# A feed-forward layer's second product: activations as the stationary operand, output weights streamed in 512 columns

**Trace summary.** How to read it: one execution, slowest core, us unless ns; L and a number is a source line. 1 busy time by engine, 2 the same in 40 slices (tenths; PEclk the granted TensorE clock), 3 DMA queues, 4 the chain that set the end, 5 groups by cost and what they waited for, 6 DMA issues and landing times.

```text
span 659.6 us, 12301 instructions
## 1 busy us (share of the span) xinstructions
PE 651.3 (99%) x4028; PEld 640.3 (97%) x4028; DVE 408.1 (62%) x642; ACT 397.4 (60%) x740; POOL 401.8 (61%) x354
## 2 busy tenths in 40 slices
PE   8899999999999999999999999999999999999998
PEld 7799999999999999999999999999999999999997
DVE  8787888888887853878688767874433232223222
ACT  7888989888988887667465447764433222222220
POOL 6677797979788684989645455986344422222221
PEclk9999999999999999999999999999999999999999
DMA  6656766675576511312200001222212010001001
GB/s 179 184 154 179 192 181 180 179 213 169 160 188 173 149 44 43 83 65 80 49 0 0 0 16 49 81 65 64 65 65 65 17 48 0 0 0 48 1 1 48
DMA packets 35365, 57.32 MB, mean 87 GB/s; under 512 B 7467, under 2 KB 12662, under 8 KB 35318
## 3 DMA queue, kind: packets, MB, share of 16 engines
q1 hardware_dynamic: 35318, 56.72, 30.4%
HBM read 33.29 MB, written 2.40 MB: 54 GB/s over the span
## 4 chain that ended last, share of the span: by engine, by line
PE 93%; DMA 2%; DVE 2%; SPq 1%; ACT 1%; issue 1%; POOL 0%; DVEq 0%; ACTq 0%
PE pH L586 10%; PE py L601 10%; PE pH L585 10%; PE py L600 10%; PE py L602 10%; PE pH L587 10%; PE pm L500 6%; PE po L529 6%; PE ps L514 6%; PE po L530 5%; PE po L531 5%; PE ps L515 5%; DVE part_max L862 1%; SPq L327 1%; DMA k_pack<-kP 1%
## 5 line engine op out<-in xcount | busy, mean ns | idle before, releaser
L1140 POOL TENSOR_TENSOR gl<-fg,gh 128x384 fp32r<-128x384 f32 x96 | 97.3, 1013 | 162.0 <-ACT gh L794 158.5
L868 DVE TENSOR_REDUCE part_max<-pm 128x1 f32<-128x384 f32 x225 | 117.4, 549 | 29.6 <-PE pm L500 28.6
L971 DVE RECIPROCAL fr<-fd 128x384 f32<-128x384 f32 x48 | 122.5, 2552 | 19.2 <-ACT fd L779 18.2
L586 PE MATMUL pH<-xl,win_h 128*128 (+1 forms) x384 | 128.3, 334 | 0.0
L587 PE MATMUL pH<-xh,win_l 128*128 (+1 forms) x384 | 128.3, 334 | 0.0
L585 PE MATMUL pH<-xh,win_h 128*128 (+1 forms) x384 | 128.3, 334 | 0.0
L602 PE MATMUL py<-gh,wout_l 128*128 128x384 f32 x384 | 128.3, 334 | 0.0
L600 PE MATMUL py<-gh,wout_h 128*128 128x384 f32 x384 | 128.3, 334 | 0.0
L601 PE MATMUL py<-gl,wout_h 128*128 128x384 f32 x384 | 128.3, 334 | 0.0
L1073 POOL TENSOR_TENSOR pl<-p,ph 128x576 fp32r<-128x576 f32 x64 | 91.3, 1433 | 39.5 <-ACT p L703 39.5
L697 ACT ACTIVATE ph<-ps 128x576 fp32r<-128x576 f32 x144 | 93.6, 650 | 27.3 <-PE ps L515 23.7
(11 more groups left out here) (86 smaller groups left out, 1266.4 us busy)
## 6 DMA issues: line engine op xcount, KB each, us to landing
kh<-k_hi SPq DMA_DIRECT2D x58, 144.0 KB, 3.1
w_raw<-w_in SPq DMA_DIRECT2D x32, 256.0 KB, 2.7
w_raw<-w_out SPq DMA_DIRECT2D x32, 256.0 KB, 2.6
q_raw<-qT SPq DMA_DIRECT2D x16, 288.0 KB, 3.1
k_pack<-kP SPq DMA_DIRECT2D x16, 288.0 KB, 3.2
v_raw<-v SPq DMA_DIRECT2D x16, 288.0 KB, 3.6
kl<-k_pack SPq DMA_DIRECT2D x32, 144.0 KB, 2.4
q<-q SPq DMA_DIRECT2D x16, 144.0 KB, 2.5
```

The costliest lines, as they stand in the source:

```text
L586: pe.matmul(out, hi, xb, start=False, stop=False)
L868: dve.tensor_reduce(part_max[:, par, j:j + 1], pm[:, at % 2, 0:MC], AX.X, ALU.max).then_inc(m_read, 1)
L971: dve.reciprocal(fr[:, b, :], fd[:, b, :]).then_inc(r_ready, 1)
```

**Timings so far.**

| what | value |
|---|---|
| time, median of 3 runs | 661.08 us (660.76 to 661.43) |
| span of the profiled execution | 659.6 us |
| TensorE matmul (PE) busy | 651.3 us, 99% of the span, 4028 matmuls |
| DVE busy | 408.1 us, 62% |
| granted TensorE clock, mean | 1.000 of full speed |
| chain that ended last | PE 93%, DMA 2%, DVE 2% |
| output stores, issue to landing | 192 KB each, 1.9 us |
| w_out loads, issue to landing | 256 KB each, median 2.6 us |

**Reference program.**

```python
def _moe2_ref(x, w_in, w_out):
    h = x @ w_in
    g = np.where(h > 0.0, h, np.exp(np.minimum(h, 0.0)) - 1.0)
    return (g @ w_out).astype(np.float32)

def reference(...):
    ...                               # attention gives x, 1152 tokens (2 x 576) of 512 features
    x = _moe_ref(x=x, **moe_kwargs)   # first layer, h * tanh(softplus(h))
    return _moe2_ref(x=x, **moe2_kwargs)
```

**Change tried.** In the second layer the second product swaps its operands. Before, a block of w_out was loaded as the weights and 384 tokens of gh or gl were streamed: four banks of three matmuls of 384 columns in each unit. After, 128 tokens of gh or gl are loaded and all 512 columns of w_out are streamed: three banks of three matmuls of 512 columns. A bank now holds 128 tokens by 512 features. The end of a tile has three DVE copies of 512 columns and three stores of 256 KB, each one contiguous block of an output that is no longer transposed on the chip. The first layer is unchanged. At the start of the second layer, bank 0 is taken over one count of y_free later.

```diff
...
             gl = sf("gl", [P, 4, TT], F32R)
             py = pf("py", [P, 4, 512])
             pH = pf("pH", [P, 4, 512])
-        out_stage = [ft[:, d] for d in range(4)]
+        out_stage = [ft[:, :, :].rearrange("p a t -> p (a t)")[:, m * DM:m * DM + DM] for m in range(TM)]
 
 
         q_in, v_in = sem("q_in"), sem("v_in")
...
 
         def wait_y(eng, tile, d):
 
-            if d < KD - 1:
+            if tile >= NT and d < TM - 1:
+                eng.wait_ge(y_filled, (KD - 1) * NT + (TM - 1) * (tile - NT) + d + 1)
+            elif tile < NT and d < KD - 1:
                 eng.wait_ge(y_filled, (KD - 1) * tile + d + 1)
             else:
                 eng.wait_ge(g2_done, NF * (tile + 1))
...
                     for par in range(2):
                         load_w(src[2 * i + par], matrix, 2 * i + par, par)
             for t in range(NT):
-                for d in range(KD):
-
-                    sp.wait_ge(y_staged, KD * t + d + 1)
-                    sp.dma_start(outT[d * P:d * P + P, t * TT:t * TT + TT], out_stage[d]).then_inc(out_done[d], 16)
-            for d in range(KD):
-                sp.wait_ge(out_done[d], 16 * NT)
+                for m in range(TM):
+
+                    sp.wait_ge(y_staged, TM * t + m + 1)
+                    at = t * TT + m * P
+                    sp.dma_start(out[at:at + P, :], out_stage[m]).then_inc(out_done[m], 16)
+            for m in range(TM):
+                sp.wait_ge(out_done[m], 16 * NT)
 
 
         @block.tensor
...
 
                 wait_w(pe, 2 * layer + 1, f)
                 pe.wait_ge(gl_ready, u + 1)
+                if layer:
+                    tokens_by_features(t, f)
+                else:
+                    features_by_tokens(t, f)
+
+            def features_by_tokens(t, f):
+
                 for d in range(KD):
                     if f == 0:
 
-                        pe.wait_ge(y_free, KD * (NT * layer + t) + d + 1)
+                        pe.wait_ge(y_free, KD * t + d + 1)
                     hi, lo = wout_h[:, f, d * P:d * P + P], wout_l[:, f, d * P:d * P + P]
-                    out = py[:, d, 0:TT]
-                    pe.matmul(out, hi, gh[:, f % 4, :], start=(f == 0), stop=False)
-                    pe.matmul(out, hi, gl[:, f % 4, :], start=False, stop=False)
-                    mm = pe.matmul(out, lo, gh[:, f % 4, :], start=False, stop=(f == NF - 1))
+                    to = py[:, d, 0:TT]
+                    pe.matmul(to, hi, gh[:, f % 4, :], start=(f == 0), stop=False)
+                    pe.matmul(to, hi, gl[:, f % 4, :], start=False, stop=False)
+                    mm = pe.matmul(to, lo, gh[:, f % 4, :], start=False, stop=(f == NF - 1))
                     if f == NF - 1 and d < KD - 1:
                         mm.then_inc(y_filled, 1)
                 mm.then_inc(g2_done, 1)
 
+            def tokens_by_features(t, f):
+
+                for m in range(TM):
+                    if f == 0:
+
+                        pe.wait_ge(y_free, KD * NT + (KD - TM) + TM * t + m + 1)
+                    tokens = slice(m * P, m * P + P)
+                    to = py[:, m, 0:DM]
+                    pe.matmul(to, gh[:, f % 4, tokens], wout_h[:, f, :], start=(f == 0), stop=False)
+                    pe.matmul(to, gl[:, f % 4, tokens], wout_h[:, f, :], start=False, stop=False)
+                    mm = pe.matmul(to, gh[:, f % 4, tokens], wout_l[:, f, :], start=False, stop=(f == NF - 1))
+                    if f == NF - 1 and m < TM - 1:
+                        mm.then_inc(y_filled, 1)
+                mm.then_inc(g2_done, 1)
 
             pe.wait_ge(xl_done, HB)
...
 
             def stage_y(t):
 
-                for d in range(KD):
-                    wait_y(dve, NT + t, d)
+                for m in range(TM):
+                    wait_y(dve, NT + t, m)
                     if t:
-                        dve.wait_ge(out_done[d], 16 * t)
-                    dve.tensor_copy(out_stage[d], py[:, d, 0:TT]).then_inc(y_staged, 1)
+                        dve.wait_ge(out_done[m], 16 * t)
+                    dve.tensor_copy(out_stage[m], py[:, m, 0:DM]).then_inc(y_staged, 1)
                     if t < NT - 1:
-                        dve.wait_ge(y_staged, KD * t + d + 1)
+                        dve.wait_ge(y_staged, TM * t + m + 1)
                         dve.sem_inc(y_free, 1)
...
```

More of the change, by code:

```diff
@@ L39, in wait, with build @@
     eng.wait_ge(sem, value)
-def build(nc, qT, kP, v, w_in, w_out, inv_rows, outT):
+def build(nc, qT, kP, v, w_in, w_out, inv_rows, out):
     HEADS, HK = kP.shape[0], kP.shape[2]
@@ L45, in build @@
     SQ = 2 * qT.shape[3]
-    DM = outT.shape[0]
-    TOK = outT.shape[1]
+    TOK, DM = out.shape
     KD = DM // P
@@ L60, in build @@
     NT = TOK // TT
+    TM = TT // P
     UNITS = NF * NT
@@ L161, in build @@
         y_filled, yh_ready, y_free, y_staged = sem("y_filled"), sem("yh_ready"), sem("y_free"), sem("y_staged")
-        out_done = [sem(f"out_done{i}") for i in range(4)]
+        out_done = [sem(f"out_done{i}") for i in range(3)]
         def slot_count(n, kt):
@@ L1205 @@
     t = {n: nc.dram_tensor(n, a.shape, F32, kind="ExternalInput").ap() for n, a in arrays.items()}
-    outT = nc.dram_tensor("outT", (DM, B * SQ), F32, kind="ExternalOutput").ap()
+    out = nc.dram_tensor("out", (B * SQ, DM), F32, kind="ExternalOutput").ap()
     inv_rows = nc.dram_tensor("inv_rows", (2, SQ), F32, kind="Internal").ap()
-    build(nc, t["qT"], t["kP"], t["v"], [t["w_in0"], t["w_in1"]], [t["w_out0"], t["w_out1"]], inv_rows, outT)
+    build(nc, t["qT"], t["kP"], t["v"], [t["w_in0"], t["w_in1"]], [t["w_out0"], t["w_out1"]], inv_rows, out)
     r = run_bass_kernel_spmd(nc, [arrays], core_ids=[0])
-    return np.ascontiguousarray(r.results[0]["outT"].T)
+    return np.ascontiguousarray(r.results[0]["out"])
```

**Estimate beforehand.** The prediction took TensorE to bound the whole second layer: -1.0 us from fewer matmuls, +0.13 for the last copy and +0.3 for the last store, about -0.6 us, gave 660.5 us, range 659.1 to 661.6.

**Effect.** New time over old: 1.0018, so close to no change.

| | before | after |
|---|---|---|
| time, median of 21 runs | 660.91 us (660.20 to 661.95) | 662.08 us (661.20 to 663.06) |
| ratio | | 1.0018, 95% interval 1.0011 to 1.0024 |
| span of the profiled execution | 659.63 us | 660.88 us |
| first matmul of the second layer's second product | 467.17 us | 467.19 us |
| start of the last matmul | 656.27 us | 657.23 us |

The kernel became slower by 1.2 us, just under 0.2%. The two profiled executions stand at the same place when the changed code begins. With the 0.02 us by which it began later, that is the 1.25 us by which the spans differ.

The account below looks back on a forecast made before the run.

Parts of the forecast that it names:

- likeliest case: Whole kernel: time within 0.2% of before, chance 0.65; faster by over 0.2% had 0.25, slower 0.10.
- TensorE sets the end, and nothing waits: Second layer: TensorE bounds it without gaps, DVE, ACT and POOL have slack, and banks are free in time.
- The fixed part of a matmul: Second layer's second product: about 7 ns fixed per matmul, 228.8 ns for 512 columns; 48 units save 1.0 us.
- The alternative that the prediction named beside its line: Second layer's second product: with columns at exactly 2.4 GHz, 13.3 ns fixed per matmul and 1.9 us saved.
- A cost by width alone: Second layer's second product: matmuls priced by column count only, 2059 ns a unit instead of 2080.
- The counter-case: Second layer: 512 columns cost 0.457 ns each like 288, 234 ns a matmul; 662.8 us, slower given 0.10.
- The tail: After the last matmul: exposed copy 0.13 us longer, 256 KB store 0.2 to 0.6 us longer, say 0.3.

**Why the prediction was wrong.**

The forecast was 660.5 us, 0.6 us less than before, in a range from 659.1 to 661.6; measured were 662.08 us, against 660.91 before. The forecast's likeliest case, a change within 0.2%, did come true, but by luck: the loss is real (ratio 1.0018, interval 1.0011 to 1.0024), it has the other sign, and it stays under 0.2% because a cost that the forecast didn't have (2.9 us) is partly made up by a saving twice as large as it had.

**The main cause.** In the second layer each unit has a first product of twelve matmuls of 384 columns and a second product, now of nine matmuls of 512. So TensorE now switches between matmuls of 384 and of 512 columns twice in every unit, and each round of two switches costs 67 ns over what the same matmuls cost in an even stream, one in which all neighbours have the same width: about 41 ns on the nine of 512 and 26 ns on the first six of 384. There are 44 switches to 512 and 43 back, so 44 x 41 + 43 x 26 ns = 2.9 us. That outweighs the saving of 1.9 us from three fewer matmuls in each of 48 units. It is shown by doing the same work with fewer switches: with two first and two second products in turn a pair of units took 8307 ns instead of 8374 and the kernel stood at 0.9996 of the time before; with four in turn four units took 16547 ns instead of 16748 and the ratio was 0.9981 (0.9972 to 0.9990). With three times as many switches for the same matmuls a unit took 4240 ns instead of 4187 and the ratio was 1.0055. The swap itself isn't the cause: swapped operands with all widths at 384 showed no excess (3640 ns a unit), all widths at 512 showed none (4760 ns), and the operands as before, but with 384 and 320 columns, showed 20 ns a unit. The same order of four in the kernel before, with no widths to switch, changed nothing (ratio 1.0000).

**TensorE sets the end, and nothing waits (right).** It stays gapless after the change, and the trace shows no wait of TensorE in the second layer; the banks were free in time, and the later count at the layer's start cost nothing: the second product began at 467.19 us against 467.17.

**The fixed part of a matmul (wrong).** The prediction drew a line through 131.7 ns for 288 columns and 173.3 ns for 384, and got 7 ns fixed and 228.8 ns for 512. The 288s came from the attention stage, where the intervals are uneven (mostly 126 to 144 ns), so that point wasn't a steady cost. That isn't only for the 384s among them. In the kernel before, twenty matmuls of 288 columns follow each other from 237.04 us on with none of 384 between, and their distances still run from 128 to 139 ns:

```profile
237.17 0.29 PE L515 MATMUL ps<-q,kl 128*128 128x288 f32 x1
237.30 0.30 PE L514 MATMUL ps<-q,kh 128*128 128x288 f32 x1
237.44 0.30 PE L515 MATMUL ps<-q,kl 128*128 128x288 f32 x1
...
238.24 0.29 PE L531 MATMUL po<-ph,vt 128*128 128x288 f32 x1
238.36 0.29 PE L514 MATMUL ps<-q,kh 128*128 128x288 f32 x1
```

Even streams took 120.0, 146.7, 173.3 and 226.7 ns for 256, 320, 384 and 512 columns: the columns at 2.4 GHz and 13.3 ns every time. The steady saving is 12 x 173.3 - 9 x 226.7 = 40 ns a unit, 1.9 us in all, where 1.0 us was forecast. The alternative that the prediction named beside its line, 13.3 ns and 1.9 us, was the true one. So this term was too small by half, and this error alone would have made the result faster than forecast.

**A cost by width alone (the step that failed).** The sum gave each matmul a price that depends only on its own width, and so put the change from one width to the other at nothing. In its place the runs showed 67 ns for each round of two changes, 2.9 us in all. The neighbours count, and they made even the untouched first product slower. The 512s' mean of 231.2 ns leaves no saving in the second product at all (2081 against 2080 ns), and the first product adds 26 ns.

**The counter-case (the size near, the reason wrong).** It put 234 ns on a 512-column matmul for a cost per column like that of the 288s, and came to 662.8 us. The time is near; but no such cost exists, since the same matmuls in an even stream take 226.7 ns.

**The tail (right, a little large).** Forecast 0.43 us longer, measured 0.30: the copy 0.13 us, from 558 to 692 ns, as the line through 384 and 576 columns said; the last store 0.12 us, where 0.3 us was put in; and 0.05 us, which the sum didn't have, because the copy starts that much later after the start of a last matmul of 512 columns (427 ns against 375). How much of the store's 0.12 us belongs to its size is not shown: in the kernels that leave out part of the second product the last store took 2.07 us with 192 KB and 2.33 us with 256 KB.

**The sum with the measured terms.** To the start of the last matmul the steady saving is 1.97 us, 0.05 more than the 1.9 of whole units, because the last matmul's own 226.7 instead of 173.3 ns lie behind that point: -1.97 + 2.92 = +0.95 us, against 0.93 in the traces. With the tail's 0.30 that is 1.25 us, the difference of the spans. For four in turn there are 11 switches to 512 and 10 back: -1.97 + 0.71 = -1.26 us, where the traces of that kernel and of the kernel before in the same order differ by 1.27.

**Open.** Why a change of width costs this is not settled. The weight loads start 2 to 4 ns after a matmul's start in even and uneven stretches alike, and the profile shows no wait in them. The 288s of the attention stage show that distances can be uneven without a change of width, there with a mean of 132.7 ns over periods of ten; what makes them so was not tested either. Each stretch is nearly the same to the nanosecond in every unit, so a chance collision with another engine isn't likely, but nothing here shows which part of TensorE makes it.

**What to carry to other kernels.**

Fewer, wider matmuls saved 13.3 ns here for each one dropped, but the changes of width that they brought into the stream cost more than that. So read the cost of a matmul from the distance of starts, in a stretch like the one that will be, and count how often the width changes. Where two widths must meet, try several units of one and then several of the other; here four at a time turned a loss of 0.18% into a gain of 0.19%, with a reordering that changed nothing where the widths were equal. And take the points of a line through costs from even streams: the uneven intervals of the attention stage were in the trace before, and were the warning.

**What the runs showed of the hardware that was not expected.**

- The cost of a load-and-matmul pair in an even stream was columns / 2.4 GHz + 13.3 ns at 256, 320, 384 and 512 columns, at a granted clock of 1.000. The Trainium skill, page "TensorE: Matmul & The Clock Gate", section "Back-to-back issue gap", gives N / 2.4 + 2.5 ns for the isolated gap. The part by columns agrees with these traces, where 256 columns more cost 106.7 ns. The fixed part doesn't, 13.3 against 2.5 ns; but the page sets its formula apart from streams of load-and-matmul pairs, and these are such a stream, so for them the measured 13.3 ns stand and the formula isn't refuted.
- A change of the streamed width disturbs up to nine matmuls behind it: 224 to 236 ns against 226.7 for 512, 171 to 185 against 173.3 for 384. It repeats nearly to the nanosecond from unit to unit. Distances can also be uneven without such a change: 128 to 139 ns in twenty matmuls of 288 columns in a row, in the attention stage.
- It isn't always a loss. Alternating 384 with 256 columns was 7 ns a unit under the even sum, with 320 columns 20 ns over it, and with 512 columns 67 ns over it.
